# Masking by one parametric relu, last-layer units two periods behind, loads and weight splitting on other queues

## The chip, the cores and the metric

The kernel runs on 1 core of one Trainium2 chip. The metric is the device time of one execution in microseconds. TensorE is called PE, VectorE DVE, ScalarE ACT, GpSimd POOL and SyncE SP; each works through its own queue in order, and they wait for each other by semaphores.

## The reference

Three stages follow each other, all in fp32: attention in which each query keeps only its 32 largest scores, then a gated network, then a second network that multiplies two projections.

```python
scores = scale * (q @ k.T)                       # 4 batches, 8 heads, 576 x 576, head width 64
kth = np.partition(scores, -32, axis=-1)[..., -32:-31]
scores = np.where(scores >= kth, scores, -1e9)
attn = softmax(scores)                           # sum + 1e-9 in the divisor
x = (attn @ v) -> [2304 tokens, 512]
h = x @ w_in;  g = h * sigmoid(1.702 * h);  x2 = g @ w_out      # 512 -> 2048 -> 512
a = x2 @ w1;  b = x2 @ w2;  y = ((a * b) @ w3) @ w_out2         # 512 -> 1024 -> 1024 -> 512
```

## The kernel before

**Tiles and slots.** The 2304 tokens are cut into 8 chunks of 288. A chunk's attention is 18 tiles of 128 queries x 576 keys, so there are 144 tiles. Every engine's program is one loop over slots; slot n belongs to tile n on DVE, and each engine does in slot n its share of tiles n+2, n, n-1, n-2 and so on. The order within a slot is written out by hand in each engine's `step`.

**A tile's way.** PE makes the scores (L627), ACT copies them from PSUM into a ring of 6 (`copy_scores`, L824), DVE searches the 32 largest by four MAX8 with three MATCH_REPLACE8 between them (`search`, L1075 to L1095, spread over slots n and n+1). In slot n+2 ACT makes two small values from the 32nd and the first (`set_edges`, L833 and L835) and a penalty `relu(thr - score) * 2^60` (`penalise`, L845), POOL subtracts the penalty from the scores (L1322), ACT takes the exponential with its sum (L855), POOL adds the epsilon (`add_eps`, L1330). In slot n+3 DVE inverts the sum (`invert`, L1103), ACT makes the high half of the probabilities (`high_probs`, L873) and POOL the low half (`low_probs`, L1341 and L1343). In slot n+4 SP sends both halves through a transposing DMA (`send_probs`), and one or two slots on PE weighs the values for a pair of heads (`weigh_values`, L646, four times a chunk).

**The networks.** All matmuls of the networks from chunk 1 on are three fp16 products (high x high, high x low, low x high) of 128 x 128 x 288, 12 to a unit. A period of 18 slots has 56 units: 16 `in` (first layer), 16 `a` and `b` (second network, of the chunk before), 16 `out` (4 blocks of 4 parts), 8 `y` (last layer, 4 blocks of 2 parts, of the chunk before), in this order (`SEQUENCE`), three to a slot. An `in` or `b` unit is followed by an evacuation or copy on ACT, a gate on DVE (L1116, L1121), a high half on ACT and a low half on POOL (L1365). Chunk 0 runs in fp32 (`whole_unit`). After the `out` units of a chunk a short chain (peak, spread over the partitions by PE, scale, high half, low half; L1220 to L1245 and L947) makes x2 for the `a` and `b` units. After the last period 24 units are left: `a`, `b` and `y` of chunk 7.

**Weights.** w3 and the last layer's weights are multiplied into one matrix on the chip (`weight_product`, L684, slots 7 to 22). Column sums of magnitudes (slots 7 to 15) give the scales. The weights are loaded in 28 pieces, split into high (ACT, L964) and low (DVE, `low_piece`, L1252), in slots 19 to 48; 24 split blocks go back to HBM and are loaded again, unit by unit (`load_ahead`), into a ring of 6.

**Loads at the start.** SP issues queries, keys and values; ACT waits for the first queries and keys to land and then issues five loads (`start_loads`, L795 to L812) before its first `copy_scores`.

## Time and profile before

| | us |
|---|---|
| median of 3 runs (1082.99 to 1087.78) | 1083.38 |
| the profiled execution, its own time | 1087.76 |
| its span, first to last instruction | 1086.0 |
| PE, DVE busy in it | 951.4, 894.4 |
| ACT, POOL busy in it | 712.5, 690.3 |

A slot begins where DVE starts the first MAX8 of a tile (L1075, 144 of them). The stages below are cut at these instructions, so they can be compared with a kernel whose slots come at other times:

| stage | slots | from, us | length, us |
|---|---|---|---|
| head, before the first search | none | 0 | 28.7 |
| weight products, magnitudes | 0 to 18 | 28.7 | 116.05 |
| pieces 0 to 11, chunk 0's first layer | 19 to 31 | 144.75 | 94.3 |
| pieces 12 to 27, start of period 1 | 32 to 48 | 239.05 | 125.6 |
| rest of period 1 | 49 to 58 | 364.65 | 54.25 |
| periods 2 to 6 | 59 to 143 | 418.9 | 513.6 |
| tail, no search any more | none | 932.5 | 153.5 |

The rows by stage give, in this order: from and to, length, busy us (and count) of PE, of PE's weight loads, DVE, ACT and POOL, TensorE's granted clock (1.00 is 2.4 GHz), the DMA engines' busy share and GB/s. In a group of instructions the figures after the bar are busy us, mean ns of one, and the idle time before them with its releasers. In such a table, an engine whose busy time equals the length sets the pace. Idle time of another engine costs nothing.

### The profile page before, as it was taken

The numbers are of one execution on the slowest core, as the hardware profiler recorded it, in microseconds if no ns is written. First come the engines' busy times: TensorE is split into PE (matmuls) and PEld (weight loads), VectorE is DVE, ScalarE is ACT, GpSimd is POOL, SyncE is SP. The second block draws the span as 40 slices with busy tenths as digits, with TensorE's granted clock in tenths as the row PEclk, the third lists the DMA queues.
The fourth block names the chain that finished last, engine by engine and source line by source line (L and its number), as shares of the span: only waits on it lengthen the run. The fifth ranks groups of instructions, "written<-read, shape, count | busy, mean of one in ns | idle before, by whom it ended". The sixth has DMA issues, their size and how long they took to land.

```text
span 1086.0 us, 22149 instructions
## 1 busy us (share of the span) xinstructions
PE 951.4 (88%) x7672; PEld 650.2 (60%) x7676; DVE 894.4 (82%) x1984; ACT 712.5 (66%) x1606; POOL 690.3 (64%) x770
## 2 busy tenths in 40 slices
PE   0358897877679899999989999999899999999988
PEld 0123344555445577667756776777577767777767
DVE  0987989999999999989999899999999999431010
ACT  0587767578676767866787578767875787443122
POOL 0365565556579876977788669867896699623001
PEclk9989998889888999999999999999999999999999
DMA  9836459977448756585637575856475637534154
GB/s 296 313 63 163 96 144 249 324 213 178 101 110 200 199 110 150 118 217 122 148 74 175 113 150 113 239 117 146 73 189 105 151 72 177 99 97 125 32 157 140
DMA packets 252112, 164.52 MB, mean 151 GB/s; under 512 B 195936, under 2 KB 208224, under 8 KB 251488
## 3 DMA queue, kind: packets, MB, share of 16 engines
q1 hardware_dynamic: 247296, 148.42, 56.8%
q10 hardware_dynamic: 4704, 14.68, 3.6%
q8 instruction: 61, 1.00, 0.4%
q14 instruction: 51, 0.42, 0.1%
HBM read 102.76 MB, written 13.11 MB: 107 GB/s over the span
## 4 chain that ended last, share of the span: by engine, by line
PE 46%; DVE 28%; issue 10%; POOL 6%; DMA 4%; ACT 4%; ACTq 2%; SPq 1%; DVEq 0%; POOLq 0%
PE ff_ps L692 37%; DVE search L1092 4%; DVE search L1080 4%; DVE search L1086 3%; PE x_T_ps L646 3%; DVE top L1083 3%; PE scores_ps L627 3%; DVE top L1075 3%; DVE gate L1116 2%; PE ff_ps L684 2%; POOL scores L1322 2%; DMA v_rows<-v_rows_in 1%; DVE top L1095 1%; POOL g_low L1365 1%; POOL scores L1341 1%
## 5 line engine op out<-in xcount | busy, mean ns | idle before, releaser
L1322 POOL TENSOR_TENSOR scores<-scores,penalty 128x576 f32<-128x576 f32 x144 | 203.0, 1409 | 157.7 <-ACT penalty L845 156.5
L692 PE MATMUL ff_ps<-x_high,w_ring 128*128 128x288 f16 x1024 | 196.8, 288 | 7.5 <-DVE x_low L1245 3.8
L1343 POOL TENSOR_TENSOR prob_rows<-scores,prob_rows 128x576 f16<-128x576 f32 x144 | 187.0, 1299 | 12.0
L1341 POOL TENSOR_SCALAR scores<-scores,inverse_total 128x576 f32<-128x576 f32 x144 | 110.8, 769 | 89.3 <-ACT prob_rows L873 88.2
L627 PE MATMUL scores_ps<-keys,queries 64*64 64x288 f32 (+1 forms) x1280 | 109.2, 449 | 64.6 <-ACT scores L824 55.4
L692 PE MATMUL ff_ps<-x_T_high,w_in_high 128*128 128x288 f16 x448 | 130.4, 291 | 22.9 <-DVE gate L1116 18.2
L692 PE MATMUL ff_ps<-x_low,w_ring 128*128 128x288 f16 x512 | 147.1, 287 | 0.0
L855 ACT ACTIVATE scores<-scores,edges 128x576 f32<-128x576 f32 x144 | 110.6, 768 | 37.0 <-POOL scores L1322 36.6
L1075 DVE MAX8 top<-scores 128x8 f32<-128x576 f32 x144 | 107.8, 748 | 28.7 <-ACT scores L824 28.7
L692 PE MATMUL ff_ps<-x_T_high,w_in_low 128*128 128x288 f16 x448 | 130.0, 290 | 0.0
L692 PE MATMUL ff_ps<-x_T_low,w_in_high 128*128 128x288 f16 x448 | 130.0, 290 | 0.0
L873 ACT ACTIVATE prob_rows<-scores,inverse_total 128x576 f16<-128x576 f32 x144 | 110.8, 769 | 27.4 <-DVE inverse_total L1103 25.8
L692 PEld LDWEIGHTS ff_ps<-x_high,w_ring 128*128 128x128 f16 x1024 | 100.5, 98 | 47.0 <-issue 14.1
L692 PE MATMUL ff_ps<-g_high,w_out_high 128*128 128x288 f16 x448 | 128.4, 287 | 0.0
L824 ACT ACTIVATE scores<-scores_ps 128x576 f32<-128x576 f32 x144 | 92.2, 640 | 54.9 <-PE scores_ps L627 28.6
L692 PE MATMUL ff_ps<-g_low,w_out_high 128*128 128x288 f16 x448 | 128.1, 286 | 0.0
L692 PE MATMUL ff_ps<-g_high,w_out_low 128*128 128x288 f16 x448 | 128.1, 286 | 0.0
L845 ACT ACTIVATE penalty<-scores,edges 128x576 f32<-128x576 f32 x144 | 111.7, 776 | 0.0
L1083 DVE MAX8 top<-search 128x8 f32<-128x576 f32 x144 | 107.8, 748 | 0.1
L1365 POOL TENSOR_TENSOR g_low<-gate,g_high 128x288 f16<-128x288 f32 x112 | 86.7, 801 | 31.7 <-ACT g_high L931 29.2
L1089 DVE MAX8 top<-search 128x8 f32<-128x576 f32 x144 | 106.4, 739 | 0.0
L1095 DVE MAX8 top<-search 128x8 f32<-128x576 f32 x144 | 106.4, 739 | 0.0
(116 smaller groups left out, 2090.0 us busy)
## 6 DMA issues: line engine op xcount, KB each, us to landing
w_ring<-second_weights SPq DMA_DIRECT2D x192, 256.0 KB, 2.9
queries<-q_T SPq DMA_DIRECT2D x32, 288.0 KB, 4.5
keys<-k_T SPq DMA_DIRECT2D x8, 576.0 KB, 6.5
out<-y_out SPq DMA_DIRECT2D x32, 144.0 KB, 2.9
v_rows<-v_rows_in SPq DMA_DIRECT2D x4, 1024.0 KB, 6.6
w_T<-w_T_in ACTq DMA_DIRECT2D x2, 2048.0 KB, 21.7
second_weight<-w ACTq DMA_DIRECT2D x2, 2048.0 KB, 15.2
w_in_whole<-w_in ACTq DMA_DIRECT2D x1, 4096.0 KB, 23.7
```

The source lines that it names most:

```text
L627: last = nc.tensor.matmul(ps[col:col + queries.stop - queries.start, half, 0:HALF], qx[part, t.g, i, queries], kx[part, t.g, i, :], start= ...
L692: last = nc.tensor.matmul(out, stationary[i], moving[j], start=first and n == 0, stop=last_one and n == 2)
L845: act.activation(pen[:, :], sc[:, t.ring(RING), :], ACT.Relu, bias=thr[:, r:r + 1], scale=-PENALTY).then_inc(pen_done, 1)
L855: act.activation(row, row, ACT.Exp, bias=negm[:, r:r + 1], scale=SCALE, accum_out=total[:, r:r + 1]).then_inc(exp_done, 1)
L873: act.activation(rows[:, rows_place(t), 0, 0:S], sc[:, t.ring(RING), :], ACT.Copy, scale=rinv[:, r:r + 1]).then_inc(prob_high, 1)
L1075: nc.vector.max(tops[:, 0:8], row).then_inc(search_a, 1)
L1083: nc.vector.max(tops[:, 8:16], rest).then_inc(search_a, 1)
L1089: nc.vector.max(tops[:, 16:24], rest).then_inc(search_b, 1)
L1095: nc.vector.max(tops[:, 24:32], rest).then_inc(search_b, 1)
L1322: pool.tensor_tensor(row, row, pen[:, :], ALU.subtract).then_inc(masked_done, 1)
L1341: pool.tensor_scalar(row, row, rinv[:, r:r + 1], 1.0, ALU.mult, ALU.mult).then_inc(norm_done, 1)
L1343: pool.tensor_tensor(rows[:, rows_place(t), 1, 0:S], row, rows[:, rows_place(t), 0, 0:S], ALU.subtract).then_inc(prob_low, 1)
```

## The change

Ten edits in one step:

1. The penalty and its subtraction go. ACT writes the masked scores in place with one parametric relu of `(score - thr) * SCALE`, whose slope below zero is 2^63. The exponential's bias becomes `(thr - max) * SCALE`, which POOL makes (`set_maximum`) instead of ACT.
2. `high_probs` (ACT) and `invert` (DVE) take tile slot-2 instead of slot-3, SP sends tile slot-3 instead of slot-4, PE weighs a pair 4 slots after its last tile instead of 5 or 6. The score ring has 5 places instead of 6.
3. `y` runs two periods behind the first layer, among the next-but-one chunk's `in` units; `out` units stand among the `a`, `b` pairs. Units per slot are a list of 2, 3 or 4, with 2 where values are weighed.
4. A period starts one slot earlier (`FIRST_UNIT_SLOT` 5 to 4), and the tail's units follow it without a gap of 3 slots. 32 units are left for the tail.
5. x_T has two buffers, by chunk.
6. ACT's five loads at the start go to SP; w_in comes in four parts in slots 3 to 6, w2 in two halves in slots 9 and 10.
7. Weight products run in slots 2 to 20, their copies on ACT one slot after the last product of a block; values are split some slots later for batch 0.
8. Of each weight piece DVE lowers the first quarter, POOL the rest, in two instructions.
9. PE runs the slot's first unit before it weighs values; SP loads ahead for the units of the slot before at the start of its step.
10. Most of the later setup slots come one slot earlier.

The diff, cut to its core:

```diff
-RING = 6
+RING = 5
-SEQUENCE = ([("in", u, 0) for u in range(NU)]
-            + [(kind, m, 0) for m in range(WBLK) for kind in ("a", "b")]
-            + [("out", m, part) for m in range(KD) for part in range(4)]
-            + [("y", m, part) for part in range(2) for m in range(KD - 1)]
-            + [("y", KD - 1, part) for part in range(2)])
+SEQUENCE = ([unit for m in range(KD)
+             for unit in (("in", 4 * m, 0), ("in", 4 * m + 1, 0), ("y", m, 0), ("y", m, 1), ("in", 4 * m + 2, 0),
+                          ("in", 4 * m + 3, 0))]
+            + [unit for m in range(KD)
+               for unit in (("a", 2 * m, 0), ("b", 2 * m, 0), ("out", m, 0), ("out", m, 1),
+                            ("a", 2 * m + 1, 0), ("b", 2 * m + 1, 0), ("out", m, 2), ("out", m, 3))])
+BEHIND = {"in": 0, "out": 0, "a": 1, "b": 1, "y": 2}
-FIRST_UNIT_SLOT = 5
-FOUR_UNITS = (4, 13)
+FIRST_UNIT_SLOT = 4
+UNITS_IN_SLOT = (3, 4, 3, 4, 2, 4, 3, 4, 2, 3, 4, 3, 3, 2, 4, 3, 3, 2)
-TAIL_SLOT = CT * (NCHUNK + 1) + FIRST_UNIT_SLOT + 3
+TAIL_SLOT = CT * (NCHUNK + 1) + FIRST_UNIT_SLOT
-WPROD_FIRST = 7
+PRODUCTS_IN_SLOT = {2: 2, 3: 2, 4: 2, 5: 2, 6: 2, 7: 2, 8: 1, 9: 2, 11: 2, 12: 2, 13: 1, 14: 2, 15: 1, 16: 2, 17: 2,
+                    18: 1, 19: 2, 20: 2}
...
 def weighed_in(slot):
-    for late in (5, 6):
-        t = Tile(slot - late)
-        if t.exists() and t.ends_pair() and late == (6 if t.pair() % PAIRS == 0 else 5):
-            return t
-    return None
+    t = Tile(slot - 4)
+    return t if t.exists() and t.ends_pair() else None
...
+    def early(a, i):
+        if i < STORED:
+            return a[:, :, 0, :]
+        return a[:, 0:PIECE // KD]
+    def late(a, i):
+        if i < STORED:
+            return a[:, :, 1:KD, :]
+        return a[:, PIECE // KD:PIECE]
...
             def start_loads():              # SP
                 load_q(0, 0)
                 load_k(0, 0)
+                sp.dma_start(wo2[:, :, :], wo2_d.rearrange("(j p) n -> p j n", p=P)).then_inc(w3_loaded[0], 16)
+                load_w3(0)
                 sp.wait_ge(zeros_set, 2)
                 load_v(0)
+                load_w3(1)
                 load_q(0, 1)
                 load_k(0, 1)
+                see_second(0, 0, KD)
             def step(slot):                 # SP
-                send_probs(Tile(slot - 4))
+                for u in units_in(slot - 1):
+                    if u.second and not (u.c == NCHUNK - 1 and u.number + 6 >= SECOND):
+                        load_ahead(u)
...
+                send_probs(Tile(slot - 3))
...
             def step(slot):                 # PE
-                ready = weighed_in(slot)
-                if ready is not None:
-                    weigh_values(ready)
                 for u in units[:1]:
                     unit(u)
+                ready = weighed_in(slot)
+                if ready is not None:
+                    weigh_values(ready)
...
-            def penalise(t):
-                act.activation(pen[:, :], sc[:, t.ring(RING), :], ACT.Relu,
-                               bias=thr[:, r:r + 1], scale=-PENALTY).then_inc(pen_done, 1)
+            def mask(t):
+                row = sc[:, t.ring(RING), :]
+                act.activation(row, row, ACT.Prelu, bias=lowered[:, r:r + 1], scale=SCALE, alpha=STEEP
+                               ).then_inc(masked_done, 1)
...
             def step(slot):                 # ACT
-                set_edges(Tile(slot - 2))
-                penalise(Tile(slot - 2))
+                set_threshold(Tile(slot - 2))
                 for u in before[-1:]:
                     evacuate(u)
-                for u in before[:-2]:
+                mask(Tile(slot - 2))
+                exponentials(Tile(slot - 2))
+                copy_scores(Tile(slot + 2))
+                for u in before[:-1]:
                     high_gate(u)
-                copy_scores(Tile(slot + 2))
...
-                high_probs(Tile(slot - 3))
...
-                exponentials(Tile(slot - 2))
                 if ready is not None:
                     high_xt(ready)
...
+                high_probs(Tile(slot - 2))
...
             def low_piece(i):               # DVE
-                for u in range(2) if i < STORED else (slice(0, PIECE),):
-                    last = nc.vector.scalar_tensor_tensor(...)
-                last.then_inc(piece_low[i % 2], 1)
+                nc.vector.scalar_tensor_tensor(early(piece_place(i, 1), i), early(piece_source(i), i), piece_scale(i),
+                                               early(piece_place(i, 0), i), ALU.mult, ALU.subtract
+                                               ).then_inc(piece_low[i % 2], 1)
             def step(slot):                 # DVE
-                invert(Tile(slot - 3))
...
                 for u in before[-1:]:
                     gate(u)
+                invert(Tile(slot - 2))
                 search(new, 2)
                 search(old, 6)
...
-            def subtract_penalty(t):        # POOL
-                pool.tensor_tensor(row, row, pen[:, :], ALU.subtract).then_inc(masked_done, 1)
+            def set_maximum(t):
+                pool.wait_ge(search_b, 3 * t.n + 3)
+                pool.tensor_scalar(above[:, r:r + 1], top[:, r, TOP_K - 1:TOP_K], top[:, r, 0:1], SCALE,
+                                   ALU.subtract, ALU.mult).then_inc(maximum_set, 1)
+            def low_piece(i):
+                pool.wait_ge(piece_high, i + 1)
+                source = late(piece_source(i), i)
+                pool.tensor_scalar(source, source, piece_scale(i), 1.0, ALU.mult, ALU.mult).then_inc(piece_scaled, 1)
+                pool.wait_ge(piece_scaled, i + 1)
+                pool.tensor_tensor(late(piece_place(i, 1), i), source, late(piece_place(i, 0), i),
+                                   ALU.subtract).then_inc(piece_low[i % 2], 1)
             def step(slot):                 # POOL
-                subtract_penalty(Tile(slot - 2))
+                set_maximum(Tile(slot - 2))
                 low_probs(Tile(slot - 3))
                 add_eps(Tile(slot - 2))
+                if slot - 1 in SPLIT_SLOTS:
+                    low_piece(SPLIT_SLOTS[slot - 1])
```

## Rows read from the trace of the kernel before

**Rows 1.** Busy time by stage; the columns are named in the section on the profile.
```profile
0.00:28.70 28.70, 1.25 (x20) 0.29 (x20) 0.00 (x0) 2.14 (x3) 1.81 (x10) 1.00 0.94 301
28.70:144.75 116.05, 81.61 (x402) 33.14 (x407) 100.22 (x229) 83.50 (x165) 64.44 (x68) 0.94 0.53 148
144.75:239.05 94.30, 74.85 (x388) 45.72 (x386) 94.09 (x195) 66.01 (x139) 52.37 (x53) 0.89 0.89 249
239.05:364.65 125.60, 97.54 (x688) 64.02 (x689) 124.52 (x253) 93.91 (x195) 91.24 (x88) 0.88 0.65 161
364.65:418.90 54.25, 52.36 (x481) 37.50 (x479) 54.04 (x120) 37.99 (x89) 40.57 (x46) 1.00 0.58 130
418.90:932.50 513.60, 497.21 (x4504) 353.33 (x4504) 494.82 (x1135) 386.20 (x922) 407.61 (x466) 1.00 0.61 139
932.50:1086.00 153.50, 146.62 (x1206) 116.22 (x1200) 26.68 (x57) 42.79 (x98) 32.30 (x42) 0.99 0.40 107
```

**Rows 2.** The head in order of time: start, length, [idle before and releaser].
```profile
9.12 1.21 PE L627 MATMUL scores_ps<-keys,queries 64*32 64x288 f32 x16 [9.12 <-DMA keys<-k_T]
...
27.96 0.65 ACT L824 ACTIVATE scores<-scores_ps 128x576 f32<-128x576 f32 x1 [25.73 <-issue]
...
28.72 0.76 DVE L1075 MAX8 top<-scores 128x8 f32<-128x576 f32 x1 [28.72 <-ACT scores L824]
```

**Rows 3.** What DVE waited for in slots 0 to 18: us, times, longest.
```profile
DVE inverse_total L1103 <- POOL total_eps L1330: 15.2, 6, 5.3
```

**Rows 4.** The tile's steps and the table load, by group: mean ns after the bar.
```profile
L1322 POOL TENSOR_TENSOR scores<-scores,penalty 128x576 f32<-128x576 f32 x144 | 203.0, 1409 | 157.7 <-ACT penalty L845 156.5
...
L1343 POOL TENSOR_TENSOR prob_rows<-scores,prob_rows 128x576 f16<-128x576 f32 x144 | 187.0, 1299 | 12.0
...
L845 ACT ACTIVATE penalty<-scores,edges 128x576 f32<-128x576 f32 x144 | 111.7, 776 | 0.0
L1341 POOL TENSOR_SCALAR scores<-scores,inverse_total 128x576 f32<-128x576 f32 x144 | 110.8, 769 | 89.3 <-ACT prob_rows L873 88.2
L873 ACT ACTIVATE prob_rows<-scores,inverse_total 128x576 f16<-128x576 f32 x144 | 110.8, 769 | 27.4 <-DVE inverse_total L1103 25.8 <-DMA probs_T<-prob_rows 1.0
L855 ACT ACTIVATE scores<-scores,edges 128x576 f32<-128x576 f32 x144 | 110.6, 768 | 37.0 <-POOL scores L1322 36.6
...
L824 ACT ACTIVATE scores<-scores_ps 128x576 f32<-128x576 f32 x144 | 92.2, 640 | 54.9 <-PE scores_ps L627 28.6 <-issue 25.7 <-POOL prob_rows L1343 0.4
...
L1330 POOL TENSOR_SCALAR total_eps<-total 128x1 f32<-128x1 f32 x144 | 37.5, 261 | 13.8 <-ACT scores L855 1.0
...
L833 ACT ACTIVATE edges<-top 128x1 f32<-128x1 f32 x144 | 28.1, 195 | 33.4 <-DVE top L1095 32.6
...
L855 ACT ACTIVATION_READ_ACCUMULATOR scores<-scores,edges 128x1 f32 x144 | 27.1, 188 | 0.0
...
L1055 ACT ACT_TABLE_LOAD x1 | 1.3, 1283 | 0.7 <-PEq L1406 0.7
```

**Rows 5.** A search step, a gate and an evacuation, by group.
```profile
L1083 DVE MAX8 top<-search 128x8 f32<-128x576 f32 x144 | 107.8, 748 | 0.1
...
L1116 DVE SCALAR_TENSOR_TENSOR gate<-tanh,ff_ps 128x288 f32<-128x288 f32 x112 | 48.7, 439 | 20.2 <-ACT tanh L920 20.2
...
L900 ACT ACTIVATE x_out<-ff_ps,act_scales 128x288 f32<-128x288 f32 x28 | 13.8, 494 | 44.9 <-PE ff_ps L692 44.7
```

**Rows 6.** DVE's lowering of weight pieces alone (L1252), in two stages, columns likewise.
```profile
144.75:239.05 94.30, 22.90 (x24) 0.89 0.89 249
239.05:364.65 125.60, 23.80 (x15) 0.88 0.65 161
```

**Rows 7.** The chain that ended last, its end: start, length, what.
```profile
964.30 77.91 PE ff_ps L692 x636
...
1044.65 1.43 DVE x_low L1245
...
1046.22 36.98 PE ff_ps L692 x288
```

163 lines of the change are left out of this document (75 added, 88 removed).

## The prediction

> **What bounds the kernel now.** I read the busy time by stage first, because the whole-run shares mix stages with different limits. The reader is to compare each engine's busy time with the length of its stage [rows 1]. In the head nobody works: DVE 0 of 28.7 us. From slot 19 to slot 143 DVE sets the pace: 94.09 of 94.30, 124.52 of 125.60, 54.04 of 54.25 and 494.82 of 513.60. PE is nearly as full in periods 2 to 6 (497.21) and alone in the tail (146.62 of 153.50). POOL, which the change relieves most, is never above 80% in a stage, so its time as such buys nothing. In slots 0 to 18 DVE is busy 100.22 of 116.05, and 15.2 of the missing 15.8 are waits of the inversion for the sum [rows 1, 3]. In order of time the head shows why it is empty: scores lie in PSUM from 9.12 + 1.21 = 10.33 us, but their copy on ACT starts at 27.96, after 25.73 us without work put down to issue [rows 2]. ACT is issuing its five loads there. So the end is DVE's time up to slot 143 plus PE's tail, and I sum the change stage by stage.
>
> **Head: 28.7 to 11.0.** ACT's loads go to SP, so the first copy can start at 10.33, takes 0.64 and the first search follows: 11.0 us, -17.7 [rows 2, 4]. SP's own issuing of these loads now stands ahead of its w_in parts and of the first transposes; the first pair is weighed in slot 8, which starts near 50 us. That cover is not wide: up to there 16.1 MB are asked for (queries, keys 2.4, w3 and the last layer 6.3, values 1.2, w1 2.1, w_in 4.2, by their shapes), and at the head's 301 GB/s they take 53 us [rows 1]. I count the gain in full here, and a loss of 3 us in the next stage. The Trainium skill speaks against it: "DMA: Bandwidth & Descriptors", section "Issuing engines are not separate DMA queues", says that issuing from several engines saves only sequencer time, usually small beside the transfer. By that rule this edit is worth almost nothing and the sum ends 17.7 higher; the row disagrees, with 25.73 us on ACT.
>
> **Slots 0 to 18: 116.05 to 108.** DVE's floor is 100.22, or -15.8. The chain behind the inversion loses the subtraction, 1.41 us, and one small value [rows 4]; product copies stand a slot later, so ACT waits less for PE. But the inversion comes a slot earlier, inside the slot that makes the sum. ACT then goes round: high probabilities 0.77, the rest of its slot, threshold 0.20, mask 0.78, exponential 0.77 + 0.19, POOL's 0.26, inversion: 3.0 us plus handshakes and the rest [rows 4]. In slots 6 to 15 the rest is magnitudes, copies of products and value splits, 2.5 to 3 us a slot, so about 5.8 to 6 against DVE's 100.22 / 19 = 5.27 [rows 1]. I leave half of the idle time, 8 us, in which the 3 us above are held: -8 (0 to -14).
>
> **The mask itself.** No row has a parametric relu. Its nearest rows are the relu with a pointer bias, 776 ns, which I take, the plain copy, 640, and the exponential with its reader, 768 + 188 [rows 4]: -0.14 to +0.18 us a tile, on an engine that is busy 386 of 513 us in periods 2 to 6 [rows 1], covered there; without that cover -20 to +26 us over 144 tiles. `set_maximum` on POOL takes `add_eps`'s 0.26.
>
> **Slots 19 to 31: 94.30 to 85.** DVE's lowering is 22.90 us in 24 instructions [rows 6]. Twelve of 256 columns, priced by the gate of 288 (439 ns [rows 5]) at 0.42, are 5.0: -17.9, floor 76.2. POOL gets 768 columns per piece, 0.769 x 768/576 + 1.299 x 768/576 = 2.76 us [rows 4], 33.1 for twelve; it loses 13 x (1.41 - 0.26) = 15.0: 52.4 + 33.1 - 15.0 = 70.5, below DVE. What is next late is DMA: 94.3 us at 249 GB/s are 23.5 MB, 78 us at 301 GB/s, and the DMA share is already 0.89, 84 us of it [rows 1]. I take 85 (78 to 94): -9.3.
>
> **Slots 32 to 48: 125.60 to 117.** DVE: 23.80 less 16 x 0.42, floor 107.4 [rows 1, 6]. POOL: 91.24 - 17 x 1.15 + 16 x 2.76 = 115.9 [rows 1, 4]; POOL becomes the bound, as the low halves of the first layer's gates also start here. I add 1 us of handshakes: 117 (110 to 125.6): -8.6.
>
> **Slots 49 to 58: 54.25 to 53.5.** DVE loses one piece's lowering; PE has no `y` here any more and follows. -0.75.
>
> **Periods 2 to 6: 513.6 to 504.** The work is the same; only idle time can go, 513.6 - 494.8 = 18.8 on DVE, 16.4 on PE [rows 1]. Before, 16 gated `in` units stood together at 3 to a slot, while `out` slots had few gates. Summing per slot with 12 x 77.91/636 = 1.47 us a unit [rows 7] and 0.44 a gate [rows 5], the new order keeps PE and DVE within 4 us of each other through a period, and PE may run about a slot ahead. But both are at 96% already and the earlier inversion ties DVE to ACT and PE more closely, so I give back half: -9.6 (-17 to 0).
>
> **Tail: 153.5 to 156.8.** It starts with 100 units instead of 96 (period 6 has 12 left instead of 16, then 56, then 32 instead of 24): 4 x 1.47 = +5.9. The wait for x2 before the last `a`, 1046.22 - 964.30 - 77.91 = 4.0 us [rows 7], has 8 `y` units to cover it: -3.8. The last `y` needs the low half of the last `b`, one `y` unit behind it instead of three: evacuation, gate, high and low half, 2.2 us less 1.47 and some order, +1.2. (152 to 160.)
>
> **Edits that cost nothing:** the ring of 5 (the copy waits for low probabilities that POOL, now 1.15 us a tile lighter, ends early in the same slot; without that cover PE's scores slip by up to 1.3 us, which the two copied tiles ahead of DVE absorb); the second x_T buffer; the moved `load_ahead`, which waits for units already run, while transposes queue behind it as before; values weighed 4 slots after instead of 5, with the transposes one slot earlier too.
>
> **The sum.** 11.0 + 108 + 85 + 117 + 53.5 + 504 + 156.8 = 1035.3 us of span, 50.7 less than 1086.0. The profiled execution took 1087.76, 1.8 over its span and 4.4 over the median of 1083.38. So 1037 for a profiled one, and **1033 us** for the median.
>
> **Rivals.**
> *Loads set the pace:* with one queue instead of two, w_in's parts run ahead of the first transposes, PE stands at the first weighing, and the piece stage stays at its 94 us of DMA. Half of the head's gain goes (+9 to 12), and 9 more: 1033 + 20 = 1053. For it: a DMA share of 0.94 and 0.89 in these stages [rows 1]. Against it: the first queries and keys landed at 9.1 us with other loads queued behind them [rows 2].
> *Coupling costs nothing:* every stage at its floor, 11 + 101 + 78 + 110 + 52.5 + 496 + 155 = 1003.5, 1001 as a median.
> *The inversion stalls DVE, slower than before:* between the end of a tile's search and its inversion DVE has five search steps, about 3.6 us at the 0.7 to 0.75 a step takes [rows 5], plus gates. The chain needs threshold 0.20, the evacuation of PE's last unit 0.49, mask 0.78, exponential 0.96, sum 0.26, about 2.9 with handshakes [rows 4, 5]. It is covered as long as that unit ends no more than 0.7 us after the search. Behind `invert` on DVE stand the searches, behind `high_probs` on ACT the evacuations that PE's banks wait for. If PE runs one unit (1.47) late, each slot loses 0.7: 0.7 x 126 slots with units is 88, less some 20 in which gates cover it: 1033 + 68 = 1101. It turns to slower from 0.4 us a slot. For it: PE is as full as DVE. Against it: 2-unit slots where values are weighed, and PE can run ahead.
> *The relu lives in another table than the exponential:* the mask then switches there and back for each tile. Only one table load is in the trace, 1283 ns [rows 4]. Two a tile add 2.57 us to ACT's 386.2 / 85 = 4.54, less the small value's 0.19: 6.9 us a slot against 6.04 [rows 1], and 30 us more in the earlier stages than before: about 1086 + 85 x 0.9 + 40 = 1200. The Trainium skill, "ScalarE: Activation LUTs", section "What ACT_TABLE_LOAD costs", gives 2.66 us a switch with its drain, which would make it 2 x 1.38 us a tile more, some 1600; no run here shows a switch, and tanh, exponential, relu and copy share the one load.
>
> **How the numbers follow.** Forecast 0.60; loads set the pace 0.17; coupling free 0.10; inversion stalls 0.10, of which 0.04 within half a percent and 0.06 slower; table 0.03. About 0.5% is what a measurement of this kernel can tell from no change. Faster 0.87, same 0.04, slower 0.09. The range takes the forecast's own bounds (1012 to 1050), the loads' case and most of the free one: 1004 to 1062.
>
> **What would show it.** First search near 11 us; ACT's idle time on issue gone. In slots 0 to 18 the wait for the sum smaller, the wait for PE's products off ACT. DVE's L1252 group near 12 us instead of 48.9; POOL the fullest engine in slots 32 to 48. No wait of the last `a` for x2. Wrong if the inversion collects tens of us of DVE's waits, if a second table load appears, or if PE waits for transposes in slots 8 to 12.

## The result and the profile after

The changed kernel takes **1069.14 us** (1066.36 to 1071.68) against 1085.25 for the kernel before in the same comparison: a ratio of 0.985, interval 0.9819 to 0.9881. That is 1.5% faster; the forecast was 1033 us, 4.6% faster, with 1062 as the upper end of its range. The direction was right, the size was not. The profiled execution took 1069.15 us, with a span of 1067.4, 32.1 more than the forecast sum of 1035.3.

The first view is the busy time by stage of the changed kernel, cut at the same slots as [rows 1] and with the same columns: from and to, length, busy us (and count) of PE, of its weight loads, DVE, ACT and POOL, clock, DMA share, GB/s.

```profile
0.00:10.71 10.71, 1.26 (x20) 0.31 (x20) 0.00 (x0) 2.14 (x3) 1.80 (x10) 1.00 0.78 247
10.71:131.79 121.08, 89.95 (x416) 37.01 (x420) 100.41 (x230) 85.63 (x149) 46.24 (x70) 0.90 0.71 198
131.79:221.75 89.96, 71.56 (x382) 45.23 (x378) 85.79 (x183) 64.64 (x122) 64.84 (x77) 0.89 1.00 265
221.75:342.28 120.53, 90.97 (x649) 59.70 (x648) 115.68 (x253) 95.69 (x180) 102.78 (x118) 0.90 0.59 148
342.28:400.92 58.64, 54.71 (x499) 38.39 (x498) 55.46 (x124) 40.17 (x84) 32.78 (x52) 1.00 0.57 130
400.92:912.83 511.91, 493.22 (x4480) 350.32 (x4478) 490.85 (x1128) 380.50 (x824) 308.40 (x456) 1.00 0.62 138
912.83:1067.36 154.53, 150.89 (x1243) 119.88 (x1241) 27.84 (x60) 45.65 (x103) 32.94 (x46) 1.00 0.43 115
```

| stage | before | forecast | after | miss |
|---|---|---|---|---|
| head | 28.7 | 11.0 | 10.7 | -0.3 |
| slots 0 to 18 | 116.05 | 108 | 121.1 | +13.1 |
| 19 to 31 | 94.3 | 85 | 90.0 | +5.0 |
| 32 to 48 | 125.6 | 117 | 120.5 | +3.5 |
| 49 to 58 | 54.25 | 53.5 | 58.6 | +5.1 |
| 59 to 143 | 513.6 | 504 | 511.9 | +7.9 |
| tail | 153.5 | 156.8 | 154.5 | -2.3 |

Head and tail came out as forecast; everything between them did not. Slots 0 to 18 even became longer than before, though DVE has the same 100 us of work in them. Part of the 49-to-58 row is bookkeeping: periods now start a slot earlier, so slot 58 is the first, heavy slot of period 2 (9.0 us). Counted from the start of period 2 in each kernel, the 85 slots that follow took 515.9 us (58 to 142), 2.3 more than before (59 to 143).

The head in order of time shows its edit at work; it answers to [rows 2]: ACT's first copy now waits for PE's first scores only.

```profile
9.96 0.65 ACT L842 ACTIVATE scores<-scores_ps 128x576 f32<-128x576 f32 x1 [7.75 <-PE scores_ps L672]
10.71 0.76 DVE L1086 MAX8 top<-scores 128x8 f32<-128x576 f32 x1 [10.71 <-ACT scores L842]
```

The groups of the new small operations answer to [rows 4]. The parametric relu costs 773 ns, the relu before 776, and there is still only one table load.

```profile
L862 ACT ACTIVATE scores<-scores,lowered_threshold 128x576 f32<-128x576 f32 x144 | 111.3, 773 | 2.5
L842 ACT ACTIVATE scores<-scores_ps 128x576 f32<-128x576 f32 x144 | 92.4, 642 | 81.0 <-POOL prob_rows L1356 54.5 <-PE scores_ps L672 26.4
L1334 POOL TENSOR_SCALAR threshold_over_maximum<-top 128x1 f32<-128x1 f32 x144 | 51.7, 359 | 119.7 <-DVE top L1106 119.3
L1067 ACT ACT_TABLE_LOAD x1 | 1.3, 1283 | 0.7 <-PEq L1430 0.7
```

In slots 0 to 18 the largest loss sits in slot 6, 13.6 us long against 4.9 before. In order of time, SP, ACT and DVE there (SPq is SP issuing a DMA):

```profile
30.98 8.59 SPq L513 DMA_TRANSPOSE probs_T<-prob_rows  x1
39.62 3.58 SPq L522 DMA_DIRECT2D w_in_whole<-w_in  x1
43.24 3.44 SPq L513 DMA_TRANSPOSE probs_T<-prob_rows  x1
47.43 0.77 ACT L890 ACTIVATE prob_rows<-scores,inverse_total 128x576 f16<-128x576 f32 x1 [9.82 <-DMA probs_T<-prob_rows]
50.77 0.16 DVE L1114 RECIPROCAL inverse_total<-total_eps 128x1 f32<-128x1 f32 x1 [7.62 <-issue]
```

ACT may not overwrite a buffer of probabilities before the transposing DMA has read it. That DMA took until 47.4 us, ACT stood for 9.82 us, and DVE, whose inversion needs the sum that comes behind it, for 7.62. The rest of the stage's miss has no such single place. DVE's waits for the sum, which answer to [rows 3], hardly shrank (15.2 us before):

```profile
DVE inverse_total L1114 <- POOL total_eps L1343: 12.4, 8, 3.9
```

DVE's quarter of the weight pieces (L1262) answers to [rows 6]; the columns are length, DVE busy (and count), clock, DMA share, GB/s. It cost 1.10 us and 1.05 us each, not 0.42.

```profile
131.79:221.75 89.96, 13.19 (x12) 0.89 1.00 265
221.75:342.28 120.53, 16.75 (x16) 0.90 0.59 148
```

### The profile page after: what moved, and what is told of

It is laid out like the page before. It is cut to its first block, busy times and chain, and to the rows that moved or that the text cites. A ratio compares the mean times of both kernels' runs of the same rounds, so it can differ in the third digit from the quotient of the medians.

```text
span 1067.4 us, 21906 instructions
## 1 busy us (share of the span) xinstructions
PE 952.6 (89%) x7672; PEld 650.8 (61%) x7676; DVE 876.0 (82%) x1972; ACT 714.4 (67%) x1462; POOL 589.8 (55%) x826
## 4 chain that ended last, share of the span: by engine, by line
PE 53%; DVE 14%; ACT 10%; issue 9%; POOL 8%; DMA 5%; SPq 1%; POOLq 0%; ACTq 0%; DVEq 0%
PE ff_ps L737 42%; PE x_T_ps L691 4%; PE scores_ps L672 4%; DVE search L1097 2%; DVE top L1094 2%; DVE search L1103 2%; DVE top L1086 2%; DMA w_T<-w_T_in 2%; DMA probs_T<-prob_rows 2%; POOL g_low L1378 1%; ACT prob_rows L890 1%; ACT scores L862 1%; DMA piece<-w 1%; POOL prob_rows L1356 1%; POOL scores L1354 1%
## 5 line engine op out<-in xcount | busy, mean ns | idle before, releaser
L737 PE MATMUL ff_ps<-x_high,w_ring 128*128 128x288 f16 x1024 | 199.0, 286 | 1.5 <-ACT x_out L917 1.1
L890 ACT ACTIVATE prob_rows<-scores,inverse_total 128x576 f16<-128x576 f32 x144 | 111.0, 771 | 58.3 <-DVE inverse_total L1114 47.6
L842 ACT ACTIVATE scores<-scores_ps 128x576 f32<-128x576 f32 x144 | 92.4, 642 | 81.0 <-POOL prob_rows L1356 54.5
L672 PE MATMUL scores_ps<-keys,queries 64*64 64x288 f32 (+1 forms) x1280 | 107.0, 442 | 38.5 <-ACT scores L842 29.9
L1378 POOL TENSOR_TENSOR ab_low<-gate,ab_high 128x288 f16<-128x288 f32 x64 | 46.9, 734 | 147.2 <-ACT ab_high L957 147.1
L1378 POOL TENSOR_TENSOR g_low<-gate,g_high 128x288 f16<-128x288 f32 x112 | 82.3, 753 | 78.3 <-ACT g_high L948 78.1
L872 ACT ACTIVATE scores<-scores,threshold_over_maximum 128x576 f32<-128x576 f32 x144 | 111.7, 775 | 16.0 <-POOL threshold_over_maximum L1334 11.9
L1354 POOL TENSOR_SCALAR scores<-scores,inverse_total 128x576 f32<-128x576 f32 x144 | 107.6, 748 | 22.1 <-ACT prob_rows L890 22.0
L1334 POOL TENSOR_SCALAR threshold_over_maximum<-top 128x1 f32<-128x1 f32 x144 | 51.7, 359 | 119.7 <-DVE top L1106 119.3
L1086 DVE MAX8 top<-scores 128x8 f32<-128x576 f32 x144 | 108.1, 751 | 10.7 <-ACT scores L842 10.7
L862 ACT ACTIVATE scores<-scores,lowered_threshold 128x576 f32<-128x576 f32 x144 | 111.3, 773 | 2.5
L737 PE MATMUL ff_ps<-ab_high,w_ring 128*128 128x288 f16 x512 | 100.7, 286 | 11.0 <-DVE gate L1127 10.5
L1106 DVE MAX8 top<-search 128x8 f32<-128x576 f32 x144 | 106.9, 743 | 0.0
## 6 DMA issues: line engine op xcount, KB each, us to landing
w_T<-w_T_in SPq DMA_DIRECT2D x2, 2048.0 KB, 17.2
w_in_whole<-w_in SPq DMA_DIRECT2D x4, 1024.0 KB, 16.4
```

The lines of the kernel that those rows point to most:

```text
L672: last = nc.tensor.matmul(ps[col:col + queries.stop - queries.start, half, 0:HALF], qx[part, t.g, i, queries], kx[part, t.g, i, :], start= ...
L737: last = nc.tensor.matmul(out, stationary[i], moving[j], start=first and n == 0, stop=last_one and n == 2)
L842: act.activation(sc[:, t.ring(RING), :].rearrange("p (a b) -> p a b", a=2), ps[:, :, 0:HALF], ACT.Copy).then_inc(s_copied, 1)
L862: act.activation(row, row, ACT.Prelu, bias=lowered[:, r:r + 1], scale=SCALE, alpha=STEEP).then_inc(masked_done, 1)
L872: act.activation(row, row, ACT.Exp, bias=above[:, r:r + 1], accum_out=total[:, r:r + 1]).then_inc(exp_done, 1)
L890: act.activation(rows[:, rows_place(t), 0, 0:S], sc[:, t.ring(RING), :], ACT.Copy, scale=rinv[:, r:r + 1]).then_inc(prob_high, 1)
```

## Experiments

All ratios are against the kernel before, run in the same comparison; us are medians, and stage lengths are from the one profiled execution of a version. The edits are shown shortened; "..." stands for code left out.

### The mask alone, the loads alone, both

The mask alone is edit 1 on the kernel before; the loads alone are edit 6 (with the slots of batch 0's values that go with it); the third run has both.

```diff
-  act.activation(pen, sc, ACT.Relu, bias=thr, scale=-PENALTY);  pool.tensor_tensor(sc, sc, pen, ALU.subtract)
+  act.activation(sc, sc, ACT.Prelu, bias=lowered, scale=SCALE, alpha=STEEP);  pool.tensor_scalar(above, ...)
```

> The kernel before with the mask edit alone: parametric relu on ACT in place of penalty and subtraction, the bias of the exponential made on POOL; slots, ring and queues as before. Theory (DVE sets the pace, POOL does not): only the wait of DVE's inversion for the sum in slots 0 to 18 (15.2 us before) can shrink, so 1075 to 1085 us, with POOL some 175 us less busy. Rival (POOL's 1.41 us in the chain of every tile holds the slots up): faster by 15 us or more, under 1070.

Measured 1074.57, ratio 0.9889 (0.9857 to 0.992). Its stages 19 to 31 and 59 to 143, and the sum line of that view:

```profile
143.16:232.82 89.66, 73.04 (x388) 44.54 (x386) 89.45 (x195) 63.29 (x122) 41.20 (x50) 0.92 0.92 260
410.69:918.88 508.19, 497.01 (x4504) 352.84 (x4504) 492.84 (x1135) 385.31 (x836) 314.23 (x467) 1.00 0.62 141
sum 1072.48, PE 948.39 PEld 647.99 DVE 884.35 ACT 707.96 POOL 536.04; mean PE 135.48 PEld 92.57 DVE 126.34 ACT 101.14 POOL 76.58
```

That is just under the range of the theory, and short of the rival's. DVE's own busy time fell from 894.4 to 884.35 us, though no instruction of DVE was touched. 6.6 us of that are the lowering of weight pieces (22.90 + 23.80 before, 18.30 + 21.83 here). The mask was booked at nothing because POOL was never full; it is worth about 12 us. In slots 19 to 31 the length falls by as much as DVE's busy time (4.6 us); in the periods it falls by 5.4 with only 2.0 of DVE's time, so a part of the gain is idle time. Whether the shorter chain of a tile (POOL's 1.41 us are out of it) gave that part was not tested apart.

> The kernel before with the loads edit alone: the five loads of ACT go to SP (w_in in four parts in slots 3 to 6, w2 in two halves in slots 9 and 10), and batch 0's value slots move with them. Theory (the whole gain of the changed kernel is its head): first search near 10.7 us instead of 28.7, and 1065 to 1073 us, as the changed kernel. Rival (the loads on one queue give part of it back in slots 5 to 9 and the other edits make up for that): 1074 to 1080 us.

Measured 1072.19, ratio 0.9881 (0.9847 to 0.9914), as the theory had it. The first search starts at 11.5 us instead of 28.7, and slots 0 to 18 take 115.5, as before: in the profiled execution the next stage gives nothing of the head's 17.2 us back. The medians differ by 14 us (9 to 17 by the interval), so a few us may be lost elsewhere. In the kernel before, ACT's five issues ran from 9.09 to 27.92 us, and two of them took more than half of that:

```profile
9.53 10.42 ACTq L806 DMA_DIRECT2D w_T<-w_T_in  x2
```

> The kernel before with the mask edit and the loads edit together, none of the others. Alone they gave 1074.6 and 1072.2 against 1086.2. Theory A (their gains lie in different stages and add up; the other edits of the change cost 5 to 10 us): 1058 to 1064 us. Theory B (both shorten the same waits in slots 0 to 18): 1067 to 1072 us, as the changed kernel.

Measured **1061.69**, ratio 0.9764 (0.973 to 0.9797): the two gains add up, as theory A had it, and this small part of the change is already faster than the whole. The other eight edits together cost 7 to 9 us.

### Why the weight pieces gave nothing

The first run leaves DVE out of the pieces in the whole change; the second has DVE lower whole pieces again, as before; the third adds the split to mask and loads.

```diff
-  nc.vector.scalar_tensor_tensor(early(place), early(source), ...)   # DVE: a quarter; POOL: the rest
+  # first run: POOL all of it.   second run: nc.vector.scalar_tensor_tensor(place, source, ...), all of it
```

> The changed kernel with all of a piece's lowering on POOL, none on DVE. In the changed kernel DVE's quarter takes 0.47 us alone and up to 1.58 us where POOL's subtraction of the same piece runs, 29.9 us in all. Theory (DVE is held by POOL and sets the pace in slots 19 to 48): DVE loses 29.9 us, POOL gains 24, and the two stages together get 10 to 20 us shorter, 1050 to 1060 us. Rival (POOL or the DMA sets the pace there): within 4 us of the changed kernel or slower.

1070.33, ratio 0.9858 (0.9832 to 0.9884): no gain, as the rival had it. DVE is idle for 16.4 us in slots 19 to 31 and 18.2 in slots 32 to 48, and together the stages are no shorter (89.8 + 123.1 us, from 90.0 + 120.5).

> The whole change, but DVE lowers whole weight pieces as before. By my sum the split is worth 18 us in slots 19 to 48: 1087. Theory now (DVE's quarter is held by POOL, and what is left over becomes waits of the inversion): slots 19 to 48 within 4 us of 210.5 together, 1063 to 1071.

1068.7, ratio 0.984 (0.9815 to 0.9866): undoing the split changes nothing, as expected. The split's term in the sum, 18 us in slots 19 to 48, was empty.

> The parametric relu and the start loads (1061.7) plus the lowering of weight pieces split between DVE (a quarter) and POOL. By my sum: slots 19 to 31 from 91.2 to 85, slots 32 to 48 from 124.1 to 117, 1048 in all. Theory now (DVE's quarter ends only when POOL's concurrent subtraction of the same piece ends, and what is left over becomes waits): DVE's group at 1.0 us or more each, not 0.42, these two stages together 0 to 6 us shorter, 1056 to 1062.

1063.28, ratio 0.9789 (0.9753 to 0.9825), against 0.9764 without the split. DVE's busy time in slots 19 to 48 falls by 22 us, and their length by nothing (91.9 + 123.6 us, from 91.2 + 124.1). The expected price of 1.0 us or more for DVE's quarter was missed: it cost 0.65 and 0.68 here, so the price alone isn't why the stages stay as long.

What holds DVE's quarter up is seen in order of time, two pieces of the changed kernel:

```profile
154.36 1.64 POOL L1386 TENSOR_TENSOR piece_split_more<-piece,piece_split_more 128x768 f16<-128x768 f32 x1
154.71 1.57 DVE L1262 SCALAR_TENSOR_TENSOR piece_split_more<-piece,scale,piece_split_more 128x256 f16<-128x256 f32 x1
...
197.42 1.65 POOL L1386 TENSOR_TENSOR piece_split<-piece,piece_split 128x768 f16<-128x768 f32 x1
198.69 0.73 DVE L1106 MAX8 top<-search 128x8 f32<-128x576 f32 x1
199.35 0.46 DVE L1262 SCALAR_TENSOR_TENSOR piece_split<-piece,scale,piece_split 128x256 f16<-128x256 f32 x1
```

The same instruction took 0.46 us after POOL had finished and 1.57 when POOL was subtracting; it then ended 0.28 us after POOL's end (156.28 against 156.00). All 28 quarters follow this, 0.46 to 1.58 us: 4 met no subtraction, 24 ended 0.28 us after one. A MAX8 beside POOL's subtraction takes its usual 0.73. The kernel before shows the same with 512 columns, two instructions to a row, first beside the subtraction of POOL's low half of the probabilities and then beside no POOL instruction:

```profile
181.92 1.28 POOL L1343 TENSOR_TENSOR prob_rows<-scores,prob_rows 128x576 f16<-128x576 f32 x1
181.94 2.46 DVE L1252 SCALAR_TENSOR_TENSOR piece_split<-piece,scale,piece_split 128x512 f16<-128x512 f32 x2
```
```profile
200.08 1.40 DVE L1252 SCALAR_TENSOR_TENSOR piece_split_more<-piece,scale,piece_split_more 128x512 f16<-128x512 f32 x2
```

In the kernel before, DVE's lowering lost about 10.5 us in this way to the low half's subtraction (L1343), and only 0.7 to the penalty's (L1322), which the mask removes; with the mask alone 4.0 us are lost to the low half. So the mask spared DVE time mostly by shifting what stands behind it in POOL's queue.

What may hold the first of the two stages instead of DVE is seen in what ACT, and what SP before it issued a piece's load (L559), waited for in slots 19 to 31 of the version with order and split (below):

```profile
ACT piece_split_more L981 <- DMA piece<-w: 10.8, 4, 4.0
ACT piece_split L981 <- DMA piece<-w3o_scratch: 6.3, 2, 4.0
ACT piece_split L981 <- DMA piece<-w: 5.7, 4, 2.0
SPq L559 <- POOL piece_split L1387: 7.9, 4, 5.5
```

Pieces have not landed when ACT wants them. The changed kernel moves 23.9 MB there at a DMA share of 1.00 and 265 GB/s, 90 us. That DMA paces this stage is argued and not shown, as no run loads fewer bytes; and it can't be all, since this version takes 92.5 us at a share of 0.90, with some loads issued late because POOL's lowering had not freed their buffer. That taking some 12 us of work off DVE doesn't shorten the stage is shown.

In slots 32 to 48 DMA is no candidate, with a share of 0.58 to 0.66. There ACT's wait for the exponential's bias, which POOL makes, grows with the split, since each piece on POOL stands ahead of it in the queue. In the version with the new order, without the split (L856) and with it (L872):

```profile
ACT scores L856 <- POOL threshold_over_maximum L1320: 3.7, 2, 2.0
ACT scores L872 <- POOL threshold_over_maximum L1335: 15.7, 4, 5.6
```

Without the new order it grows from 1.3 to 10.7 us. The work went from a full DVE into POOL's queue, on which ACT and then DVE wait; no run gives the pieces another place in that queue, so this too is argued.

### Queues and rings

> The changed kernel with the four parts of w_in issued by ACT at the end of its slots 3 to 6, so that they go through ACT's queue and not ahead of the transposes on SP's. Theory (transposes stand behind w_in on SP's queue): ACT's 9.8 us wait of the high probabilities for a transpose in slot 6 falls under 3 us and slots 5 to 8 get 6 to 9 us shorter, 1060 to 1064 us. Rival (the DMA engines are full whatever the queue): the wait stays above 6 us and the time within 3 us of the changed kernel.

```diff
-  load_w_in on SP (slots 3 to 6)
+  load_w_in on ACT, same slots
```

1073.93, ratio 0.9892 (0.9859 to 0.9925), some 5 us above the whole change. ACT's wait for the transposes stays (10.5 us, longest 9.0), as the rival had it for the wait: it isn't SP's queue order.

> The changed kernel with a ring of gates of 5 places instead of 6, for comparison with the late inversion. Both theories: within 3 us of the changed kernel, 1066 to 1072.

1067.86, ratio 0.9837 (0.9804 to 0.987): a ring of 5 for the networks' tiles changes nothing, so the runs below may use it to make room.

> The fastest version so far (mask, loads, new order: 1057.4) with the four parts of w_in issued in slots 6 to 9 instead of 3 to 6 (4.2 MB less in flight when the first transposes are sent), the magnitudes of w_in one slot later, w2 one slot later. Theory (the first transposes wait for the bytes ahead of them in the DMA engines): slot 7 falls from 10.5 to 6 us or less, ACT's longest wait for the transposes under 3 us, slots 0 to 18 from 114.4 to 108 to 112, 1051 to 1056. Rival (the transposes are slow by themselves, or the magnitudes now wait for w_in): slots 0 to 18 at 113 or more, 1056 to 1060.

```diff
-W_IN_LOADS = {3: 0, 4: 1, 5: 2, 6: 3};  W2_LOADS = {9: 0, 10: 1};  MAGNITUDE_SLOTS = {..., 9: 2, 10: 3, ...}
+W_IN_LOADS = {6: 0, 7: 1, 8: 2, 9: 3};  W2_LOADS = {10: 0, 11: 1}; MAGNITUDE_SLOTS = {..., 10: 2, 11: 3, ...}
```

The edit is made on the version with mask, loads and new order (below, 1057.41). **1051.45**, ratio 0.9676 (0.9647 to 0.9705), the fastest of all. Slot 7 falls from 10.5 to 4.9 us, slots 0 to 18 from 114.4 to 111.2, as the theory had it. Its profiled execution was 4.9 us above its median and no faster than that of the version without the edit (spans of 1054.5 us both; what slots 0 to 18 gain is lost behind slot 32), so where the median's 6 us sit isn't shown. ACT's wait for the transposes up to slot 18, without this edit and with it:

```profile
ACT prob_rows L874 <- DMA probs_T<-prob_rows: 9.1, 1, 9.1
```
```profile
ACT prob_rows L874 <- DMA probs_T<-prob_rows: 2.0, 1, 2.0
```

So the first transposes waited because of the loads of w_in: issued later these let them through, issued by another engine they did not. That the bytes stood ahead of them in the DMA engines is the reading that fits both.

### The order of units and the early inversion

> The changed kernel with the old order of units (first layer, then a and b, then out, then y one period behind, tail three slots later); units per slot as in the change. Theory A (the new order costs time in the full periods): the 85 slots from the start of period 2 took 515.9 us in the changed kernel and 508.2 with the mask edit alone; with the old order back they fall by 5 us or more, 1060 to 1065 us. Theory B (the new order is neutral there and helps only the wait for x2 in the tail): 1069 to 1075 us.

```diff
-SEQUENCE with y among in, out among a and b;  BEHIND y: 2;  TAIL_SLOT = ... + FIRST_UNIT_SLOT
+SEQUENCE as before;                           BEHIND y: 1;  TAIL_SLOT = ... + FIRST_UNIT_SLOT + 3
```

1083.92, ratio 0.9995 (0.9969 to 1.0021): inside the whole change the new order is worth 15 us; periods take 532.9 without it. Both theories had expected the old order to cost nothing here.

> The changed kernel with edit 2 undone: inversion and high probabilities of tile slot-3, transposes of tile slot-4, values weighed 5 slots after, a score ring of 6, periods one slot later; to make room the ring of gates has 5 places instead of 6. Theory A (the inversion in the slot of its own sum closes a loop through ACT and POOL, and DVE waits for it): DVE's waits for the sum fall from 42 us to under 20, 1045 to 1060 us. Theory B (PE and DVE are simply full, the waits only move to gates): within 4 us of the changed kernel.

1195.93, ratio 1.101 (1.098 to 1.1041), far from both theories. This run tells nothing of the inversion: POOL's low half of tile n-3 then waited for a high half that ACT makes after the exponential, and the next exponential's bias stood behind it on POOL (288.5 us of ACT's waits).

> The parametric relu and the start loads on SP (measured together: 1061.7) plus the new order of units: y among the next-but-one chunk's first layer, 2 to 4 units a slot, the tail without a gap. Pairs weighed 5 slots after their last tile, the inversion still in the slot after the sum. Theory (the order saves DVE's and PE's idle time in the periods whatever the place of the inversion): 1050 to 1058, the five periods at 500 or less, the tail 154.5 to 157. Rival (the order's 15 us, seen with the early inversion, only hides the harm of the early inversion): 1060 to 1070, periods 508 or more.

1057.41, ratio 0.9738 (0.9703 to 0.9772), as the theory had it. The second x_T buffer, the tail without a gap, a ring of 5 for the networks' tiles and weighing always 5 slots after go with the order. Its periods and tail:

```profile
395.43:895.59 500.16, 493.54 (x4495) 354.33 (x4494) 492.91 (x1130) 379.94 (x832) 311.25 (x463) 1.00 0.64 141
895.59:1054.53 158.94, 155.29 (x1292) 123.28 (x1290) 28.33 (x62) 45.76 (x103) 33.42 (x47) 1.00 0.44 117
```

10.7 us less in the periods than mask and loads alone (510.9), 5.4 more in the tail: near what the new order was forecast to do, here without the early inversion. By the medians the order is worth 4 us here.

> The parametric relu, the start loads, the new order and the split lowering of pieces, the inversion still late: the whole change but for the early inversion, and what goes with it. If the early inversion is the only part that harms, this is the fastest: 1045 to 1056. If order or pieces need it: 1060 to 1070, about the time of the whole change.

1062.45, ratio 0.9784 (0.9749 to 0.9818), in the second of the two expected ranges and 5 us above the version with the order and without the split. DVE's quarters cost 0.59 and 0.63 here, DVE's busy time in slots 19 to 48 is 24 us lower than in that version, and both stages are 1.3 us longer:

```profile
127.11:219.60 92.49, 76.56 (x388) 46.68 (x386) 78.61 (x184) 61.89 (x122) 59.83 (x72) 0.89 0.90 252
219.60:345.40 125.80, 90.86 (x601) 58.22 (x600) 109.32 (x251) 92.99 (x175) 98.41 (x115) 0.84 0.58 149
```

> The parametric relu and the start loads (1061.7) plus the early inversion alone: high probabilities and inversion of tile n-2 in slot n, transposes and weighing a slot earlier, ring of 5, old order of units. Theory (inverting in the slot that makes the sum closes a loop DVE-ACT-POOL-DVE within a slot, and DVE pays): 1075 to 1085, DVE waits for POOL's sum over 40 us in the whole, periods over 520. Rival (the loop costs only beside the new order; alone it is covered): 1066 or less, DVE's waits for the sum under 20 us.

```diff
-  invert(slot - 3), high_probs(slot - 3), send_probs(slot - 4), weighed 5 or 6 slots after;  RING = 6
+  invert(slot - 2), high_probs(slot - 2), send_probs(slot - 3), weighed 4 slots after;       RING = 5
```

**1107.18**, ratio 1.019 (1.0146 to 1.0235): slower than the kernel before, and than the theory's 1075 to 1085; 45 us above mask and loads. With the inversion go the start of the periods and of the weight products one slot earlier, the second x_T buffer, PE's order of weighing, and the order of ACT's slot, so the 45 us belong to all of these together. DVE's waits for POOL's sum rise by as much, 43.5 us. With mask and loads, and here:

```profile
DVE inverse_total L1101 <- POOL total_eps L1329: 32.9, 20, 6.6
DVE inverse_total L1096 <- POOL total_eps L1324: 76.4, 48, 4.2
```

One slot of the changed kernel (58, the first of period 2, from 391.89; the first two rows still belong to slot 57) shows the round, in order of time:

```profile
390.97 0.41 ACT L903 ACTIVATE x_T_high<-x_T_ps 128x288 f16<-128x288 f32 x1 [2.10 <-PE x_T_ps L691]
391.28 0.77 ACT L890 ACTIVATE prob_rows<-scores,inverse_total 128x576 f16<-128x576 f32 x1
392.94 0.76 ACT L862 ACTIVATE scores<-scores,lowered_threshold 128x576 f32<-128x576 f32 x1
393.74 0.78 ACT L872 ACTIVATE scores<-scores,threshold_over_maximum 128x576 f32<-128x576 f32 x1
394.27 1.28 POOL L1356 TENSOR_TENSOR prob_rows<-scores,prob_rows 128x576 f16<-128x576 f32 x1
394.42 0.18 ACT L872 ACTIVATION_READ_ACCUMULATOR scores<-scores,threshold_over_maximum 128x1 f32 x1
395.65 0.19 POOL L1343 TENSOR_SCALAR total_eps<-total 128x1 f32<-128x1 f32 x1
395.65 0.65 ACT L842 ACTIVATE scores<-scores_ps 128x576 f32<-128x576 f32 x1 [1.04 <-POOL prob_rows L1356]
395.87 0.16 DVE L1114 RECIPROCAL inverse_total<-total_eps 128x1 f32<-128x1 f32 x1 [1.12 <-POOL total_eps L1343]
```

ACT loses 2.10 us to PE, so mask and exponential end late. Then POOL's low half of the tile before stands between the sum (394.60) and the epsilon (395.65), and ACT's copy waits for the same low half. Two suspects, then, the ring and POOL's order, and four runs on them.

> The whole change with a ring of 6 scores instead of 5 (and a ring of 5 for the networks' tiles, which alone changed nothing): ACT's copy no longer waits for POOL's low half of the tile before, 54.5 us of waits in the whole change. Theory (those waits push high probabilities and gates on ACT back, and DVE and PE with them): 1058 to 1064, periods 505 or less. Rival (ACT has the time; what DVE waits for is the sum that stands behind the low half on POOL): 1066 to 1071, DVE's waits for the sum still about 42 us.

```diff
-RING, FF_RING = 5, 6
+RING, FF_RING = 6, 5
```

1068.41, ratio 0.9838 (0.9787 to 0.9888): nothing, as the rival had it. The 54.5 us of waits of ACT's copy went, and ACT's waits for the inversion rose from 47.6 to 81.5: the same idle time in another place.

> As the run with a ring of 6, and on POOL the epsilon of tile n-2 stands ahead of the low half of tile n-3 instead of behind it. Theory (POOL's 2.03 us between sum and inversion are what DVE waits for): DVE's waits for the sum fall from 42 us to 15 or less, nearly all in slots 0 to 18, periods 498 to 503, 1050 to 1058. Rival (ACT's round is the length of the slot, or the low half that now ends later holds up the transposes): within 4 us of the run with a ring of 6 alone.

```diff
-  low_probs(Tile(slot - 3));  add_eps(Tile(slot - 2))
+  add_eps(Tile(slot - 2));    low_probs(Tile(slot - 3))
```

1113.95, ratio 1.0266 (1.022 to 1.0311): my theory fell, and the rival too, as the run is 45 us slower. POOL now waits 313.9 us, 144 times, for ACT's exponential, with the low half behind it. The transposes leave later, PE waits 30.0 us for them, and the exponential 59.0 us for its bias. DVE's waits for the sum go up:

```profile
DVE inverse_total L1114 <- POOL total_eps L1343: 71.1, 60, 4.3
```

> As the run with the epsilon first, and DVE lowers the whole weight pieces as before the change. From the pair with and without the split beside the new order (1062.5 against 1057.4) 2 to 6 us less than the run before it: 1046 to 1054. Rival (with the early inversion the split pays, since DVE's waits came from elsewhere): the same or slower.

1109.75, ratio 1.0229 (1.0186 to 1.0272): 4 us less than the run before it, the step that was expected, on top of the same harm.

> The run of the early inversion alone beside mask and loads with the old order of units (1107.2), with a ring of 6 and the epsilon first on POOL. Theory (POOL's queue order is the harm): most of the 45 us come back, 1060 to 1075, DVE's waits for the sum from 76 to under 35 us. Rival (the loop through ACT is the harm): 1090 or more.

1238.05, ratio 1.1407 (1.1357 to 1.1457): with the old order the same edit is far worse, with 152.4 us of DVE's waits for the sum. The theory fell, and the rival's 1090 or more came true.

So the ring is not the harm, and of the two orders on POOL the one that the change has is the better. These runs don't clear POOL's queue as such: in one order the epsilon stands behind the low half, in the other the low half behind the epsilon's wait. What is left is the round itself: search, threshold, mask, exponential, sum and inversion, closed within one slot through three engines in order. That the early inversion and what goes with it costs is shown (45 us with the old order of units, with 43.5 more of DVE's waits for the sum); that the round is the cause is argued, as no run varies it alone, and which link would have to be shortened stays open.

## Why the prediction missed

**Head, 28.7 to 11.0: right.** 10.7 in the change, 11.5 alone, and the loads alone are 14 us faster by the medians. [rows 2] was read a little too simply: of ACT's 25.73 us without work about 7 were waits for the first queries and keys, and 18.8 the five issues. The rule of the Trainium skill that spoke against it ("DMA: Bandwidth & Descriptors", "Issuing engines are not separate DMA queues") has two halves. That issuing is usually small beside the transfer did not hold here: taking the five issues off ACT alone shortened the head by 17.2 us. That all queues end on the same DMA engines did: w_in issued by ACT instead of SP left the waits where they were.

**Slots 0 to 18, 116.05 to 108: wrong, 121.1.** The step that failed is "I leave half of the idle time, 8 us, in which the 3 us above are held". I had the figure that mattered, 16.1 MB up to 53 us, and used it for the weighing in slot 8 alone. The first transposes are sent from slot 3 on, while those loads still run, and ACT's next high half needs their buffer. That alone is 9.8 us of ACT and 7.6 of DVE in slot 6, which grew by 8.7 us of the 13.1 missed. Sending w_in later took that wait away in the fastest version. The rest is the other half of the step: DVE still waits 12.4 us for the sum in this stage.

**The mask, no cost and no gain: cost right, gain missed.** 773 ns against the 776 I took, no second table. The failed sentence is that POOL "is never above 80% in a stage, so its time as such buys nothing". A subtraction on POOL holds up DVE's lowering of weight pieces, which reads two operands from SBUF, so DVE's busy time already contained waiting for POOL. The Trainium skill states such a rule ("SBUF — State Buffer", section "SBUF: two separate sides"): DVE and GpSimd share a pair of ports, and an instruction of either that needs it locks the other out for its whole length, DVE's with two SBUF inputs among them when the one on GpSimd reads SBUF. The traces agree: 0.46 us free, 1.57 under POOL's instruction, end 0.28 us after it. By that rule DVE's quarter loses time whenever POOL's subtraction has already started, as it had for 24 of the 28. The mask alone took 10.0 us off DVE's busy time and about 12 off the kernel; the rest of its gain was not taken apart. The trace of before could have told: within the sum in [rows 6] the same 512-column instruction takes 0.73 us with no POOL subtraction under it and up to 1.80 with one.

**Slots 19 to 48, 85 + 117: wrong, 90.0 + 120.5.** Two steps failed. The price of DVE's quarter, 0.42 from the gate, was 1.07 on the mean; the gate has an operand in PSUM and takes 0.42 to 0.46 us with or without a POOL subtraction beside it. And the larger one: "DVE sets the pace: 94.09 of 94.30" was read as the only bound. Three versions with 12.6 to 16.4 us of DVE's time free in slots 19 to 31 kept a length of 89.8 to 92.5. I had named DMA as next and priced it by 301 GB/s, from the head, where 160 of 3,742 packets are under 512 bytes; in this stage 17,296 of 31,331 are, and at a share of 1.00 it makes 265, 90 us for the same bytes instead of 78. That the small packets make the difference was not tested. In slots 32 to 48 POOL, forecast as the fullest engine, is busy 102.8 us and DVE 115.7; what keeps that stage long is not shown, ACT's longer wait for POOL is the nearest trace of it. What the change gained in slots 19 to 31, 4.3 us, the mask alone gains too (4.6); undoing the split lengthens the two stages by 3.5 us in the profile and the whole by nothing.

**Periods, 504: right for the new order, wrong for the change.** The order's term of -9.6 measured -10.7 in the periods once it stood beside mask and loads, and +5.4 in the tail (forecast +3.3). That the two are so near is partly luck: the 9.6 was what was left after half had been given back, in part for the early inversion, which that run doesn't have. What I left at half of the idle time, "the earlier inversion ties DVE to ACT and PE", takes it all back: 515.9 over the same 85 slots of the periods.

**Ring of 5, cover by POOL's low half: the cover is gone, at no price.** The wait that I called hidden appears, 54.5 us in 61 waits; the run with 6 places shows that removing it is worth nothing.

**Tail, 156.8: right,** 154.5, with three units more than before instead of four. The wait for x2 is gone as forecast; PE's waits in the tail are down to

```profile
PE ff_ps L737 <- POOL ab_low L1378: 0.5, 1, 0.5
PE ff_ps L737 <- DVE x_low L1256: 0.3, 1, 0.3
```

**The rivals.** *Loads set the pace* had the right place and the wrong shape: nothing is lost of the head, 5 us are lost behind it, and the piece stage does stay near 90. Its 1053 was nearer to 1069 than the forecast. *The inversion stalls DVE* was the mechanism that fits best, given 0.10: with the old order of units, and what goes with it, it costs 45 us and makes the version slower than the kernel before. The new order hides most of that (the whole change is some 7 us above the version with late inversion and split). I priced its chain at 2.9 us without a wait in it and left out that it passes through POOL behind the low half of another tile. *Coupling free* and *another table* fell.

## What to carry to other kernels

An engine that is busy through a whole stage can have another bound right behind it: in slots 19 to 31 the first 4.6 us of DVE's time went with 4.6 us of length, the next 12 with none. So take time off an engine and see whether the stage moves, and watch for instructions of one form whose duration varies, since these may contain another engine's time. A loop over several in-order engines that closes within one slot can cost more than its chain's length, since each link stands in a queue with other work; a slot of slack was the cheaper choice here. Of ten edits in one step, three (mask, loads, order) were worth 29 us, and with w_in sent later 34; the others, each booked as free or as a gain, took 12 of the 29 back.

## What was not expected of the hardware

- DVE's `scalar_tensor_tensor` with two SBUF operands, 256 columns, took 0.46 to 1.58 us according to POOL's subtraction beside it, and ended 0.28 us after it where it was held. MAX8 and MATCH_REPLACE8 stayed at 0.73 to 0.76.
- With w_in's 4.2 MB issued in slots 3 to 6, ACT waited up to 9.8 us for a transposing DMA to read its buffer; with them issued in slots 6 to 9 the wait was 2.0 us.
- The DMA engines at full share moved 265 GB/s in the piece stage, where over half of the packets are under 512 bytes, against 301 in the head at 0.94.
- Five loads issued by ACT kept it from 9.09 to 27.92 us; one issue took 0.42 us, two others 10.42 together.
